# Two chained feed-forward networks: input turned on VectorE, products four pairs ahead, rounding to integers, g rounded on ScalarE a step behind

## What was changed

- The input is loaded in squares of 32 columns (packets of 128 bytes, halo included) and turned by one VectorE transpose; TensorE's transposes and ScalarE's copies out of PSUM go away.
- First products run four pairs ahead, not three. The three PSUM slots are used in plain rotation.
- Rounding: ScalarE adds 0.25 and writes int32; VectorE subtracts the integer (less the 0.25) from h; the fold (Abs) goes away, and so does the sine's bias.
- In the first network, g_hi of a pair is made on ScalarE for all 8 pairs, one step behind the pair's cosine; VectorE multiplies for the pair before, after it has reduced the newest.
- In the second network, VectorE rounds g a step behind too, and turns acc_a before the function of the newest pair.
- GpSimd's subtraction for xa_lo waits for xa_hi alone, not for xb as well.
- All steps are unrolled in one sequence over 512 pairs, with one set of semaphores for most of the signals.

```diff
-LEAD = 3
+LEAD = 4
-        def turn_input(pe, i, t):
-            ...
-            for q in range(BLOCKS + BLOCKS // 2):
-                n = slice(q * P, (q + 1) * P)
-                mm = pe.transpose(dst[:, n], x_raw[:, b, n], ident[:])
-            mm.then_inc(x_turned, 1)
+        def turn_input(dve, t):
+            wait_x_loaded(dve, t)
+            if t > 0:
+                dve.wait_ge(mix_step, MIX * t)
+            dve.transpose(x_t[:, 0:WIDE_A + WIDE_B], x_raw[:, t % 2, 0:WIDE_A + WIDE_B]).then_inc(x_turned, 1)
+        def first_product(pe, n):
+            if n >= SLOTS:
+                pe.wait_ge(g_ready, n - SLOTS + 1)
+            if n % PAIRS == 0:
+                l, t = n // PAIRS1, n % PAIRS1 // PAIRS
+                pe.wait_ge(x_hi[l], 2 * (t + 1))
+                pe.wait_ge(xa_lo_ready[l], t + 1)
+                pe.wait_ge(xb_lo_ready[l], t + 1)
+            first_part(pe, n, ("hi", "lo", "b")).then_inc(h_ready, 1)
 ...
+            for n in range(2, LEAD):
+                first_product(pe, n)
+            for n in range(ALL_PAIRS):
+                ...
+                if n + LEAD < ALL_PAIRS:
+                    first_product(pe, n + LEAD)
+                second_product(pe, n)
-                act.activation(phase[:, n, :], slots[n][:],
-                               ACT.Identity, bias=ROUND).then_inc(s1.inner, 1)
+            act.activation(phase[:, n % SLOTS, :].bitcast(I32), slots[n % SLOTS][:],
+                           ACT.Identity, bias=QUARTER).then_inc(rounded, 1)
-                act.activation(phase[:, n, :], phase[:, n, :], ACT.Abs).then_inc(s1.folded, 1)
-                act.activation(phase[:, n, :], phase[:, n, :], ACT.Sin,
-                               bias=math.pi / 2, scale=-TWO_PI).then_inc(s1.func, 1)
+            act.activation(phase[:, s, :], phase[:, s, :], ACT.Sin, scale=-TWO_PI).then_inc(func1, 1)
-                dve.scalar_tensor_tensor(phase[:, n, :], phase[:, n, :], ROUND, slots[n][:],
-                                         ALU.subtract, ALU.subtract).then_inc(s1.reduced, 1)
+            dve.scalar_tensor_tensor(phase[:, s, :], phase[:, s, :].bitcast(I32), QUARTER, slots[s][:],
+                                     ALU.subtract, ALU.subtract).then_inc(reduced, 1)
+        def g_hi_on_act(act, n):
+            act.wait_ge(g_ready, n + 1)
+            wait_freed(act, n)
+            act.activation(g_hi[:, n % G_BUFS, :], g[:, n % 2, :], ACT.Copy).then_inc(g_hi1, 1)
+        def scalar_program(act):
+            ...
+            for n in range(-LEAD, ALL_PAIRS):
+                t, k = n // PAIRS, n % PAIRS
+                if in_layer1(n + LEAD):
+                    round_turns(act, n + LEAD)
+                    if k == 1 and 0 <= t < TILES - 1:
+                        hi_parts1(act, t + 1)
+                    if k == PAIRS - 1 and t >= 0:
+                        take_output1(act, t)
+                    if n < 0 and EARLY_PIECES + n + LEAD < PIECES:
+                        hi_of_weights(act, EARLY_PIECES + n + LEAD)
+                    cosine(act, n + LEAD)
+                    if k == 4 and piece_at(t) is not None:
+                        hi_of_weights(act, piece_at(t))
+                if in_layer1(n + LEAD - 1):
+                    g_hi_on_act(act, n + LEAD - 1)
+                if in_layer2(n + LEAD):
+                    exponential(act, n + LEAD)
+                ...
+        def vector_program(dve):
+            ...
+            for n in range(-LEAD, ALL_PAIRS + 1):
+                t, k = n // PAIRS, n % PAIRS
+                if in_layer2(n + LEAD - 1):
+                    g_hi_on_dve(dve, n + LEAD - 1)
+                if in_layer1(n + LEAD):
+                    reduce_turns(dve, n + LEAD)
+                if n < 0 and EARLY_PIECES + n + LEAD < PIECES:
+                    lo_of_weights(dve, EARLY_PIECES + n + LEAD)
+                if in_layer1(n + LEAD - 1):
+                    times_cosine(dve, n + LEAD - 1)
+                if k == 1 and 0 <= t < TILES - 1:
+                    lo_part_b1(dve, t + 1)
+                if k == 1 and 0 <= t < TILES - 2:
+                    turn_input(dve, t + 2)
+                u, steps = mixes_at(n)
+                for m in steps:
+                    mix(dve, u, m)
+                ...
+                if k == PAIRS - 1 and t >= TILES:
+                    turn_output_a(dve, t - TILES)
+                    sum_output_b(dve, t - TILES)
+                if in_layer2(n + LEAD):
+                    linear_unit(dve, n + LEAD)
+                if k == 0 and t > TILES:
+                    turn_output_b(dve, t - 1 - TILES)
+        def lo_part_a1(pool, t):
+            b = t % 2
+            pool.wait_ge(x_hi[0], 2 * t + 1)
+            pool.tensor_tensor(xa_lo[:, b, :], mixed[:, 0, :], xa_hi[:, b, :].bitcast(F32),
+                               ALU.subtract).then_inc(xa_lo_ready[0], 1)
```

More of the change, by code:

```diff
@@ L30 @@
 TOK = 512
+HALF = TOK // 2
+SQUARE = 32
 TWO_PI = 2.0 * math.pi
-ROUND = 1.5 * 2.0**23
-LEAD = 3
+QUARTER = 0.25
+LEAD = 4
 G_BUFS = 4
+SLOTS = 3
 class Weights:
@@ L87, in mixed_ffn_kernel @@
     PAIRS = CHUNKS // 2
[L88 to L92, removed]
+    TILES = BATCH * SEQ // TOK
+    PAIRS1 = TILES * PAIRS
+    ALL_PAIRS = 2 * PAIRS1
     STAGE = 1024
-    LOOPED = ITERS - 2
-    assert D == 192 and DB * 2 == P and BATCH == 4 and PAIRS == 8 and IT_PAIRS % G_BUFS == 0
+    WIDE_A = SQUARE + TOK
+    WIDE_B = SQUARE + HALF
+    assert D == 192 and DB * 2 == P and BATCH == 4 and PAIRS == 8 and HALO < SQUARE
     mid = nc.dram_tensor("mid", (TILES, 2 * P, TOK), F32, kind="Internal").ap()
@@ L209, in wait_stage, with piece_at, in_layer1, in_layer2 @@
             eng.wait_ge(stage_loaded[stage_of[m]], 16 * loads)
[L212 to L241, removed]
+        def piece_at(t):
+            return t - PIECE_TILE + PIECES if PIECE_TILE <= t < PIECE_TILE + PIECES else None
+        def in_layer1(n):
+            return 0 <= n < PAIRS1
+        def in_layer2(n):
+            return PAIRS1 <= n < ALL_PAIRS
+        def wait_freed(eng, n):
+            if n >= G_BUFS:
+                eng.wait_ge(g_free, n - G_BUFS + 1)
+        def wait_g_hi(eng, n):
+            if n < PAIRS1:
+                eng.wait_ge(g_hi1, n + 1)
+            else:
+                eng.wait_ge(g_hi2, n - PAIRS1 + 1)
+        def wait_x_loaded(eng, t):
+            eng.wait_ge(x_loaded[t % BATCH], 16 * LOADS1 * (t // BATCH + 1))
+        def wait_mid_loaded(eng, t):
+            eng.wait_ge(mid_loaded[t % 2], 16 * LOADS2 * (t // 2 + 1))
+        def wait_out_stored(eng, t):
+            eng.wait_ge(out_stored[t % BATCH], 16 * STORES * (t // BATCH + 1))
+        def first_part(pe, n, terms):
+            layer, r, b = layers[n // PAIRS1], n % PAIRS, n // PAIRS % 2
             for half in range(2):
                 f = slice((2 * r + half) * P, (2 * r + half + 1) * P)
-                dst = slots[n][:, half * TOK:(half + 1) * TOK]
+                dst = slots[n % SLOTS][:, half * TOK:(half + 1) * TOK]
                 if "hi" in terms:
@@ L254, in first_part @@
             return mm
[L256 to L266, removed]
@@ L296, in second_product @@
+        def second_product(pe, n):
+            layer, r, b = layers[n // PAIRS1], n % PAIRS, n % G_BUFS
+            done = n // PAIRS
+            if r == 0 and 0 < done <= TILES:
+                pe.wait_ge(y_a_ready, done)
+            elif r == 0 and done > TILES:
+                pe.wait_ge(out_ready, 2 * (done - TILES) - 1)
             halves = [(2 * r + half, slice(half * TOK, (half + 1) * TOK)) for half in range(2)]
             def part_a(weights, src, first=False, last=False):
-                for k, n in halves:
-                    mm = pe.matmul(acc_a[:], lhsT=weights[:, k, :], rhs=src[:, b, n],
+                for k, m in halves:
+                    mm = pe.matmul(acc_a[:], lhsT=weights[:, k, :], rhs=src[:, b, m],
@@ L304, in part_b @@
             def part_b(src, first=False, last=False):
-                for k, n in halves:
+                for k, m in halves:
                     mm = pe.matmul(acc_b[:], lhsT=layer.out_b[:, k, :, :].rearrange("p a d -> p (a d)"),
-                                   rhs=src[:, b, n], start=(first and k == 0),
+                                   rhs=src[:, b, m], start=(first and k == 0),
                                    stop=(last and k == CHUNKS - 1))
                 return mm
-            wait_hi(pe, s, i, c)
+            wait_g_hi(pe, n)
             part_a(layer.out_a_hi, g_hi, first=True)
@@ L315, in second_product @@
                 part_b(g_hi)
-            pe.wait_ge(s.g_lo_ready, pairs(i, c + 1))
+            pe.wait_ge(g_lo_ready, n + 1)
             part_a(layer.out_a_hi, g_lo, last=True)
[L318 to L321, removed]
+            if r == 0 and 0 < done <= TILES:
+                pe.wait_ge(y_b_ready, done)
+            elif r == 0 and done > TILES:
+                pe.wait_ge(y_b2_ready, done - TILES)
```

(301 more changed lines are left out.)

566 lines of the change are left out of this document (109 added, 457 removed).

## What the kernel has to compute

```python
# x (4, 4096, 192), weight (8, 7): softmax taps per head, causal 7-tap mix along the sequence
w = softmax(weight, axis=-1)
mixed[b, s, c] = sum(w[head(c), k] * x_pad[b, s + k, c] for k in range(7))
x1 = mixed.reshape(16384, 192)
h = x1 @ moe_w_in            # 192 x 2048
x2 = (h * np.cos(h)) @ moe_w_out   # 2048 x 192
h = x2 @ moe2_w_in
g = np.where(h > 0, h, np.exp(np.minimum(h, 0)) - 1)
return g @ moe2_w_out
```

## The kernel as it stood

| | |
|---|---|
| Time, median of 3 | 2420.45 us (2420.34 to 2422.72) |
| Profiled execution, time / span | 2421.24 us / 2419.5 us |
| Granted TensorE clock, mean | 0.999 |
| TensorE busy | 2363.9 us, 98% |
| VectorE busy | 1602.2 us, 66% |
| ScalarE busy | 1573.0 us, 65% |
| GpSimd busy | 1346.1 us, 56% |

### Profiler output for the unedited kernel

One profiled execution on the slowest core, in us unless ns is written; L12 is line 12 of the kernel. 1 busy time (PEld: TensorE's weight loads), 2 busy tenths in 40 slices (PEclk: granted clock), 3 DMA queues, 4 the chain that ended last, 5 costly groups with the idle time before them and its releaser, 6 DMA issues.

```text
span 2419.5 us, 27901 instructions
## 1 busy us (share of the span) xinstructions
PE 2363.9 (98%) x10432; PEld 1939.1 (80%) x10432; DVE 1602.2 (66%) x1941; ACT 1573.0 (65%) x1875; POOL 1346.1 (56%) x595
## 2 busy tenths in 40 slices
PE   6999999999999999999999999999999999999998
PEld 4888888888888888887878778787787877877877
DVE  8888888888888888888764544444444444454444
ACT  6888888888888888887755444545445444454443
POOL 2555555555555555656665555555555555555554
PEclk9999999999999999999999999999999999999999
DMA  3101101001011011110111111111111111111100
GB/s 88 31 16 31 31 16 31 24 22 31 16 31 31 16 31 38 36 40 27 53 40 35 27 33 40 27 33 36 28 35 27 33 40 27 33 27 34 39 14 13
DMA packets 170039, 76.29 MB, mean 32 GB/s; under 512 B 127920, under 2 KB 148400, under 8 KB 169904
## 3 DMA queue, kind: packets, MB, share of 16 engines
q1 hardware_dynamic: 169360, 74.38, 11.6%
q10 hardware_dynamic: 544, 0.13, 0.0%
HBM read 45.12 MB, written 29.36 MB: 31 GB/s over the span
## 4 chain that ended last, share of the span: by engine, by line
PE 85%; issue 5%; ACT 4%; POOL 4%; DVE 3%; DMA 0%; ACTq 0%; DVEq 0%; POOLq 0%; PEld 0%
PE acc_a L300 26%; PE acc_b L306 17%; PE slot L253 8%; PE slot L247 8%; PE slot L248 8%; PE slot L250 8%; PE slot L252 8%; POOL g_lo L432 3%; ACT phase L929 1%; ACT phase L927 1%; DVE g_hi L420 1%; DVE out_t L388 1%; PE slot L498 1%; ACT phase L601 0%; ACT phase L610 0%
## 5 line engine op out<-in xcount | busy, mean ns | idle before, releaser
L432 POOL TENSOR_TENSOR g_lo<-g,g_hi 128x1024 fp32r<-128x1024 f32 x512 | 1248.5, 2438 | 1063.3 <-DVE g_hi L420 901.1
L949 DVE SCALAR_TENSOR_TENSOR g<-phase,slot 128x1024 f32<-128x1024 f32 x256 | 312.7, 1222 | 596.5 <-ACT phase L929 596.5
L927 ACT ACTIVATE phase<-slot 128x1024 f32<-128x1024 f32 x256 | 263.2, 1028 | 582.6 <-PE slot L253 582.6
L736 DVE TENSOR_TENSOR g<-phase,slot 128x1024 f32<-128x1024 f32 x256 | 311.7, 1218 | 172.8 <-ACT phase L618 172.8
L247 PE MATMUL slot<-xa_hi,in_a_hi 128*128 128x512 f32 x1024 | 399.9, 391 | 5.0 <-DVE g L736 4.0
L601 ACT ACTIVATE phase<-slot 128x1024 f32<-128x1024 f32 x256 | 263.6, 1030 | 212.5 <-PE slot L253 211.6
L248 PE MATMUL slot<-xa_hi,in_a_lo 128*128 128x512 f32 x1024 | 399.3, 390 | 0.0
L250 PE MATMUL slot<-xa_lo,in_a_hi 128*128 128x512 f32 x1024 | 398.7, 390 | 0.0
L252 PE MATMUL slot<-xb,in_b_hi 128*128 128x512 f32 x1024 | 398.7, 389 | 0.0
L253 PE MATMUL slot<-xb,in_b_lo 128*128 128x512 f32 x1024 | 398.6, 389 | 0.0
L300 PE MATMUL acc_a<-g_hi,out_a_hi 128*128 128x512 f32 x1024 | 322.6, 396 | 23.8 <-DVE out_t L388 23.2
(11 more groups left out here) (84 smaller groups left out, 2361.6 us busy)
## 6 DMA issues: line engine op xcount, KB each, us to landing
x_raw<-mid SPq DMA_DIRECT2D x64, 256.0 KB, 2.9
x_raw<-in_x SPq DMA_DIRECT2D x32, 256.0 KB, 2.9
mid<-y_a SPq DMA_DIRECT2D x32, 256.0 KB, 2.0
mid<-y_b SPq DMA_DIRECT2D x32, 256.0 KB, 2.2
x_t<-mid SPq DMA_DIRECT2D x64, 128.0 KB, 3.4
out<-out_t SPq DMA_DIRECT2D x128, 64.0 KB, 1.9
out<-out_t SPq DMA_DIRECT2D x128, 32.0 KB, 1.7
x_raw<-in_x SPq DMA_DIRECT2D x62, 64.0 KB, 2.7
```

The lines of the kernel that those rows point to most:

```text
L432: pool.tensor_tensor(g_lo[:, c % G_BUFS, :], g[:, c % 2, :], g_hi[:, c % G_BUFS, :].bitcast(F32), ALU.subtract).then_inc(s.g_lo_ready, 1)
L736: dve.tensor_tensor(g[:, c % 2, :], phase[:, n, :], slots[n][:], ALU.mult).then_inc(s1.g_ready, 1)
L949: dve.scalar_tensor_tensor(g[:, (c + LEAD) % 2, :], phase[:, n, :], 1.0, slots[n][:], ALU.subtract, ALU.max).then_inc(s2.g_ready, 1)
```

## Expected

The prediction took the matrix engine (TensorE), 98% busy, to bound the kernel. Sum: 2420.45 less 21 (transposes), less 36 (accumulator waits), plus 11 (first network's loop), less 4 (start) = 2370 us; range 2354 to 2396 us.

## On the chip

The edit saved 2.5% of the run time.

2360.09 us (2359.29 to 2360.52) against 2420.62 us for the kernel before, measured beside it: ratio 0.9748, 95% interval 0.9731 to 0.9765, 60.5 us less. The profiled execution has a span of 2358.4 us.

The account below looks back on a forecast made before the run.

Parts of the forecast that it names:

- VectorE's order in the second network: Second network, each new tile: TensorE's wait for the turning of the accumulator was to go whole, 36 us off.
- The transposes: First network: six transposes a tile leave TensorE, 0.66 us a tile, 21 us off in 32 tiles.
- the loop of the first network: ScalarE and VectorE in the first network: 4.51 us a pair plus input split and handovers, estimated to cost 11 us.
- The start: Start of the kernel: shorter with the folding gone, by estimate 4 us off.
- the lower end of its range: Whole kernel: 2354 us, the case with no loss in the first network's loop.
- a loop of 4.65 us: First network: the loop of ScalarE and VectorE at about 4.65 us a pair, given for the range's upper end, 2396 us.

## Looking back

### Why the prediction was right, and where a term was not

The kernel became 60.5 us faster (2420.62 to 2360.09 us); forecast were 2370 us, 50 us less, with a range of 2354 to 2396 us. TensorE, 98% busy before, was relieved of waits and of work. The main cause, in two parts that were each put back alone in the changed kernel:

- **VectorE's order in the second network: 33.8 us.** TensorE waited at each new tile for VectorE to turn the accumulator, 23.2 us in 31 waits, because the newest pair's function, the sum of a later tile's input and the newest pair's rounding stood ahead of the turning. With that order put back in the changed kernel the time was 2393.90 us and the 23.2 us were back. The prediction took 36 us for it, from TensorE's weight loads, which stood idle for 35.6 us. That was the better measure: the waits of the matmuls alone come to 23 us.
- **The transposes: 21.9 us.** The prediction took 21 us from the chain of waits, 0.66 us for the six of a tile. Six transposes of a constant a tile, put back on TensorE alone, gave 2382.02 us.

What the prediction said of the cause of the waits was right but not whole. It named the function and the rounding of the newest pair as what the turning stands behind; it left out the sum of the next but one tile's input, 0.68 us, in the same place. Moved two steps earlier in the kernel before, and nothing else, that sum took 14.6 us off (2405.80 us).

The prediction gave no gain to the depth of four pairs as such, and with three pairs ahead the changed kernel took 2359.91 us, the same.

**The term that was mis-sized is the loop of the first network: 11 us were to come back, and none did.** There ScalarE rounds a pair, VectorE reduces it and multiplies the pair before, and ScalarE copies that one's product to g_hi before it rounds the next. The prediction added these four end to end as the records show them, 4.51 us a pair, plus handovers and, once a tile, the input split. Measured from rounding to rounding it is 4.39 us, and 4.62 us in the step with the split. A copy to g_hi lasts 1.07 us by its record, but the next rounding begins 0.97 us after it; the product begins 1.14 us after the reduction began, which lasts 1.22 us. So in this loop records of neighbours on one engine overlap by 0.08 to 0.10 us, at two places, and that outweighs the two handovers from one engine to the other, of 0.03 to 0.04 us. The Trainium skill, page "Perfetto Trace Analysis", section "Optimizing Scalar/DVE Operations", says that a profiled latency includes a write acknowledgement that overlaps with the next instruction; this trace agrees that neighbours overlap, by 0.08 to 0.10 us, and doesn't show what the overlapping part is. So the loop lies 0.14 us a pair under the 4.53 us that TensorE takes for a pair, and at 31 tile ends ScalarE waits for TensorE, 33.8 us in all. From 40 us on TensorE never waits for the loop.

That such a loop does bind once it is longer is shown: with the fold (1.06 us) put back in it, it takes 5.29 us a pair and the kernel 2574.86 us, though ScalarE is busy for only 804 of 1000 us in that stretch. So the integer rounding, which makes the fold unnecessary, took nothing off TensorE that a run shows, but with the fold back in this order of ScalarE's work the gain is gone. Whether the kernel before, with its own order, could have given up the transposes and kept the fold was not tried.

The start was to give 4 us, and it gave none. At 100 us the kernel before had issued 308 matmuls of 512 columns and the changed kernel 306, though in the kernel before TensorE had by then also done 24 transposes, 2.6 us at 0.66 us for six. Apart from the transposes, the changed kernel is thus some 3 us later there, by estimate. What makes it later was not tried.

The two parts that were put back make 55.7 us; 4.8 us of the 60.5 are left, and with those 3 us there are some 8 us to explain. Part of it shows in the first network: between 100 and 1100 us the kernel before issued 4313 matmuls of 512 columns, the changed kernel with the six idle transposes 4332, 19 matmuls of 0.227 us or 4.3 us more. The transposes were not dearer in their old place, since six take 0.66 us in both traces. But in the trace of the kernel before, TensorE's weight loads also wait in the first network for GpSimd's g_lo and for ScalarE's copy of the accumulator, y_a, nearly all of it from 960 us on. Their waits from 100 to 1215 us (what waited, for what: us, times, longest):

```profile
PEld acc_a L300 <- POOL g_lo L432: 5.1, 8, 0.9
PEld acc_a L300 <- ACT y_a L367: 3.3, 7, 0.5
```

In the same stretch the weight loads of the changed kernel have no wait, with the idle transposes or without them. The prediction put these waits at nothing. They are of the size that is left, but no run put them back alone, and which part of the new order ended them stays open.

Without the loop's 11 us the prediction's own sum is 2359 us, next to the measured 2360.09 us (the lower end of its range, said to have no loss in the loop, lies 5 us under that sum, and a loop of 4.65 us gives 2390 us, not the 2396 us of its upper end). That the two meet is partly luck: the order gave 2 us less than forecast and the start some 7 us less, against 1 us more from the transposes and some 8 us of waits that the sum left out.

### What to carry to other kernels

When one engine is 98% busy, list its waits: here the wait at each tile boundary came from the order on another engine, where work that could wait stood ahead of the one operation that the busy engine needed. The idle time of the weight loads priced that wait better than the waits of the matmuls (35.6 and 23.2 us, against 33.8 measured). Compare a loop over two engines with the pace of the busy engine by the distance of starts, not by the sum of durations, and not by busy shares: against 4.53 us a pair on TensorE, 4.39 us fitted and 5.29 us did not, at 74% and 80% of ScalarE's time.

### What the runs showed of the hardware

VectorE and GpSimd hold each other up in the rows below, and the change shifted who waits. In the second network the mean rounding to g_hi on VectorE went from 713 to 820 ns, and the subtraction for xb from 720 to 1358 ns. The trace after, VectorE:

```profile
1718.24 1.36 DVE L434 TENSOR_TENSOR xb<-x_raw,xb 64x512 fp32r<-64x512 f32 x1 [3.31 <-ACT xb L313]
...
1722.99 1.61 DVE L471 CAST g_hi<-g 128x1024 fp32r<-128x1024 f32 x1
```

and GpSimd in the same stretch:

```profile
1717.77 1.29 POOL L596 TENSOR_TENSOR xa_lo<-x_raw,xa_hi 128x512 fp32r<-128x512 f32 x1 [0.35 <-ACT xa_hi L312]
1721.66 2.40 POOL L584 TENSOR_TENSOR g_lo<-g,g_hi 128x1024 fp32r<-128x1024 f32 x1 [2.61 <-DVE g_hi L471]
```

The subtraction for xb begins while GpSimd's for xa_lo runs and ends 0.54 us after it; the rounding (0.69 us elsewhere) begins inside a g_lo and ends 0.54 us after that one. In the kernel before, the two subtractions did not meet at this point of a tile: GpSimd's began at 1799.67 us and VectorE's at 1801.79 us. There it was the other way about: VectorE's xb took 0.69 us, and a g_lo that started 0.05 us after it took 2.90 us instead of 2.40. The Trainium skill, page "SBUF — State Buffer", section "Who interferes with whom", says that a VectorE operation with two SBUF inputs, or a copy in a two-port mode, and a GpSimd operation that reads SBUF lock each other out, and that the second to issue waits until the first is done. These rows agree, though none shows the mode in which the rounding runs. It cost nothing here, since TensorE waits for neither.
